# Rounds that split x, and the last round, in another order of work: a three-stage fp32 kernel on one core

### Which function is being tuned?

```python
x = attention(q, k, v)                  # 4 batches, 8 heads, 576 positions, window 64, head size 64
h = x @ w_in                            # 512 x 2048
g = where(h > 0, h, exp(min(h, 0)) - 1)
x = g @ w_out                           # 2048 x 512
logits = x @ w_gate                     # 8 experts
P = exp(logits - logits.max())
for _ in range(8):
    P /= P.sum(1, keepdims=True) + 1e-09
    P /= P.sum(0, keepdims=True) + 1e-09
    P *= N / E
out = sum(P[:, e:e+1] * (maximum(x @ w1[e], 0) @ w2[e]) for e in range(8))
```

### What was edited?

It moves work between places of the same programs. In the attention stage ACT and DVE make piece 6 of chunk 0 one step later. In the rounds that split x, ACT and DVE make pieces of x ahead of hidden splits, two pieces per window stand one place earlier (steps 5 and 6 of chunks 3 to 5), one sum of x moves from window 12 to window 11, `act_f` of the last quarter comes before `s3`, `s1` and the split in round 1 (after `s3` in round 11), `s2` moves into the next window in rounds 1 and 11, some adds into `yacc` and the copies of the gate's logits move ahead, and POOL's lo parts of weights wait in windows 12 to 14 for a split of h in place of a bank read. The last round has its down steps in the order `LAST_DOWN`, its hidden pieces in the order `LAST_PIECES`, and its last bank pair is added and stored in two halves.

```diff
+LAST_DOWN = (0, 3, 2, 5, 4, 1, 6)
+LAST_PIECES = (0, 5, 3, 2, 4, 1, 6)
...
-        for at, step in ((1, 3), (2, 4), (3, 5), (4, 6)):
+        for at, step in ((1, 3), (2, 4), (3 if cc < CHUNKS else 2, 5), (4 if cc < CHUNKS else 3, 6)):
...
-            XSUMS[w + 1][0] = [(cc, 2)]
+            if cc == CHUNKS:
+                XSUMS[w][5] = [(cc, 2)]
+            else:
+                XSUMS[w + 1][0] = [(cc, 2)]
...
-            for step, at in enumerate((0, 1, 4, 5, 6, 7, 9)):
+            for step, at in enumerate((0, 1, 4, 5, 6, 7, 9 if cc else 10)):
...
-            for quarter, step in ((H11, 1), (H22, 4), (H21, 5), (H12, 6)):
+            for quarter, step in ((H21, 5), (H22, 4), (H11, 1)):
...
+            sp.wait_ge(half_read, 1)
+            sp.dma_start(rows[:, 2, first:first + HT], yq(CHUNKS - 1, H12)[:, 0]).then_inc(stored, 16)
+            wait_y(sp, ROUNDS - 1, 6)
+            sp.dma_start(rows[:, 3, first:first + HT], yq(CHUNKS - 1, H12)[:, 1]).then_inc(stored, 16)
...
+                if w == 2:
+                    weight_sum_t3(g + 1, 1)
                 pool.wait_ge(s_lo_done, STEPS * w + 1)
...
-                if GATE_WINDOW < w <= MAX_WINDOW:
-                    pool.wait_ge(c_read, 3 * w + 2)
-                elif w >= 1:
+                if w >= 1:
                     pool.wait_ge(s_lo_done, STEPS * (w - 1) + STEPS)
...
+                if w == 2:
+                    snap_p1(r)
+                if w == FF_ROUNDS:
+                    x_piece(1)
                 if down:
                     hi(before, 3)
...
-                if w == FIRST[CHUNKS - 1]:
+                if w != FF_ROUNDS:
                     x_piece(1)
...
+                if w == FIRST[CHUNKS - 1]:
+                    x_piece(2)
+                    x_piece(3)
+                if FF_ROUNDS <= w < FF_ROUNDS + CHUNKS:
+                    x_piece(2)
                 if up and w > 0:
                     hi(r, 0)
...
+                if r == ROUNDS - 1 and step == 6:
+                    dve.wait_ge(half_done, 1)
+                    dve.wait_ge(y_read, y_count(r, step) - 1)
+                    nc.vector.tensor_tensor(acc[:, 0], d_banks(r, step)[:, 0], acc[:, 0], ALU.add).then_inc(half_read, 1)
+                    dve.wait_ge(d_done, STEPS * r + STEPS)
+                    nc.vector.tensor_tensor(acc[:, 1], d_banks(r, step)[:, 1], acc[:, 1], ALU.add).then_inc(y_read, 1)
+                    return
...
+                if w == FF_ROUNDS:
+                    add_y(before, 0)
+                    x_los(w, 1)
                 if down:
                     lo(before, 3)
                     s4(before)
...
+                if w == FIRST[CHUNKS - 1] or FF_ROUNDS < w < FF_ROUNDS + CHUNKS:
+                    x_los(w, 1)
+                gate_work(w, 1)
+                gate_work(w, 2)
                 if down:
                     lo(before, 4)
...
+                elif w == ROUNDS - 1:
+                    s3(r)
+                    s1(r)
+                    lo(r, 2)
+                    lo(r, 1)
+                    s2(r)
+                elif w == 1:
+                    act_f(r, 3)
+                    s3(r)
+                    s1(r)
+                    lo(r, 1)
...
+                    if j == 0 and half is not None:
+                        last.then_inc(half, 1)
...
-                if step >= 2:
-                    wait_y(pe, r, step - 2)
+                at = down_order(r).index(step)
+                if at >= 2:
+                    wait_y(pe, r, down_order(r)[at - 2])
                 elif r > 0:
-                    wait_y(pe, r - 1, step + STEPS - 2)
+                    wait_y(pe, r - 1, at + STEPS - 2)
...
-                        down_step(w - 1, step)
+                        down_step(w - 1, down_order(w - 1)[step])
```

128 lines of the change are left out of this document (93 added, 35 removed).

### What does the profiler show before the change?

The page is one execution under the profiler, slowest core; times in us unless marked ns, Lnnn a source line. Parts: engine busy times, 40 slices in busy tenths (PEclk is TensorE's granted clock), DMA queues, the critical chain, the costliest instruction groups (busy, mean ns, idle before and its releaser), DMA issues.

```text
span 1887.9 us, 31368 instructions
## 1 busy us (share of the span) xinstructions
PE 1861.3 (99%) x11640; PEld 1827.6 (97%) x11640; DVE 1507.5 (80%) x1834; ACT 836.6 (44%) x1401; POOL 657.9 (35%) x513
## 2 busy tenths in 40 slices
PE   8999999999999999999999999999999999999998
PEld 6688999999999999999999999999999999999998
DVE  5778777879998897877878878787788787787877
ACT  6876655656574524333334333343333333432422
POOL 6645233233433344233342433332323324233220
PEclk9999999999999999999999999999999999999999
DMA  9884766663557675666666666657666666666654
GB/s 254 289 319 158 249 213 208 218 231 115 206 191 250 236 254 197 243 226 208 219 226 216 211 226 225 224 206 245 217 222 215 222 224 208 226 227 210 215 189 151
DMA packets 96654, 414.75 MB, mean 220 GB/s; under 512 B 9576, under 2 KB 10744, under 8 KB 96504
## 3 DMA queue, kind: packets, MB, share of 16 engines
q1 hardware_dynamic: 96504, 412.74, 63.9%
HBM read 374.88 MB, written 37.82 MB: 219 GB/s over the span
## 4 chain that ended last, share of the span: by engine, by line
PE 91%; DVE 3%; issue 2%; DMA 1%; ACT 1%; POOL 1%; SPq 0%; DVEq 0%; ACTq 0%; POOLq 0%
PE ps L1350 30%; PE ps L1355 29%; PE ps L1357 29%; PE ps L1314 1%; PE ps L1330 1%; PE ps L1340 1%; DMA scratch<-k_dram 1%; DMA wraw<-moe_w_out_dram 1%; DVE xs L965 1%; DVE hb L1076 0%; DVE yacc L1103 0%; DVE ss L1008 0%; POOL scratch L584 0%; ACT ss L809 0%; PE ps L1307 0%
## 5 line engine op out<-in xcount | busy, mean ns | idle before, releaser
L809 ACT ACTIVATE ss<-hb 128x768 fp32r<-128x768 f32 x420 | 346.6, 843 | 696.3 <-DVE hb L1083 367.2
L1350 PE MATMUL ps<-xs,w1t 128*128 128x384 f32 x1680 | 563.3, 335 | 9.6 <-DVE xs L965 4.4
L1350 PE MATMUL ps<-ss,w2t 128*128 128x384 f32 x1680 | 562.2, 335 | 1.3 <-DVE ss L1008 1.0
L1355 PE MATMUL ps<-xs,w1t 128*128 128x384 f32 x1680 | 563.2, 335 | 0.0
L1357 PE MATMUL ps<-xs,w1t 128*128 128x384 f32 x1680 | 562.1, 335 | 0.0
L1355 PE MATMUL ps<-ss,w2t 128*128 128x384 f32 x1680 | 562.0, 335 | 0.0
L1357 PE MATMUL ps<-ss,w2t 128*128 128x384 f32 x1680 | 561.8, 334 | 0.0
L1103 DVE TENSOR_TENSOR yacc<-ps,yacc 128x768 f32<-128x768 f32 x396 | 377.6, 953 | 171.1 <-PE ps L1357 166.8
L1008 DVE TENSOR_TENSOR ss<-hb,ss 128x768 fp32r<-128x768 f32 x420 | 394.2, 954 | 17.1 <-ACT ss L809 12.2
L613 POOL TENSOR_TENSOR w1t<-wraw,w1t 128x512 fp32r<-128x512 f32 x140 | 188.9, 1362 | 476.9 <-DVE ss L1008 316.5
L613 POOL TENSOR_TENSOR w2t<-wraw,w2t 128x512 fp32r<-128x512 f32 x140 | 188.2, 1363 | 435.0 <-DVE hb L1031 226.4
(11 more groups left out here) (96 smaller groups left out, 1285.7 us busy)
## 6 DMA issues: line engine op xcount, KB each, us to landing
xs<-x_store SPq DMA_DIRECT2D x388, 768.0 KB, 4.3
wraw<-moe_w_dram SPq DMA_DIRECT2D x32, 1024.0 KB, 7.0
x_store<-xs SPq DMA_DIRECT2D x32, 768.0 KB, 4.6
pb<-p_store SPq DMA_DIRECT2D x24, 384.0 KB, 4.1
x_store<-w2t SPq DMA_DIRECT2D x10, 768.0 KB, 4.3
scratch<-q_dram SPq DMA_DIRECT2D x16, 288.0 KB, 5.1
scratch<-k_dram SPq DMA_DIRECT2D x16, 288.0 KB, 7.0
scratch<-v_dram SPq DMA_DIRECT2D x16, 288.0 KB, 7.4
```

Source lines behind the costliest of these rows:

```text
L809: nc.scalar.activation(ss[:, step, 0, :], hq(r, HOME[step]), ACT.Copy).then_inc(s_hi_done, 1)
L1350: nc.tensor.matmul(bank, w_parts[:, step, 0, cols], hi, start=step in FRESH and kt == 0, stop=False, skip_group_check=True)
L1355: nc.tensor.matmul(bank, w_parts[:, step, 0, cols], lo, start=False, stop=False, skip_group_check=True)
```

### How fast was the old version?

| | |
|---|---|
| median of 3 runs | 1888.43 us (1887.8 to 1891.03) |
| profiled execution, its own time | 1889.7 us |
| its span, first to last instruction | 1887.9 us |
| granted TensorE clock, mean over the span | 0.997 |
| PE busy | 1861.3 us, 99% |
| DVE, ACT, POOL busy | 1507.5, 836.6, 657.9 us |

### Faster or slower?

Faster: a run takes 0.88% less time than it did.

The changed kernel takes 1872.48 us (median of four runs, 1871.18 to 1873.49); the kernel before, beside it, 1888.99 us (four runs, 1887.8 to 1891.03). The ratio is 0.9912, with a 95% interval from 0.9900 to 0.9925. Run again later, the same code took 1871.79 us (median of five) and the ratio was 0.9913 (0.9899 to 0.9926). The forecast was 1871.8, in a range of 1866.0 to 1880.5.

What follows compares the result with a forecast made beforehand. TensorE, busy 99% of the span, bounds the kernel; only its idle stretches and clock can give time back. Gains summed to 16.6 us, from the median 1888.43 to 1871.8 (profiled 1889.7 to 1873.1); range 1866.0 to 1880.5.

Steps and rivals of the forecast that it cites:

- Attention: Attention stage: piece 6 of chunk 0 one step later ends ACT's wait for POOL's sum; gain 3.3 us, bounds 1.8 and 3.5.
- Round 2: Round 2, 6.75 us too long: earlier `act_f` and splits remove waits and the clock fall; gain 4.2, bounds 3.0 and 6.0.
- The three residues: Lateness left in round 2: up step 3 by 0.4 us, up step 4 by 0.5, up step 6 by 0.9; 1.8 stay.
- the chain on SP: Round 2's second limit: stores and waiting loads, 25.9 us; load lands at 196.5 to 197.7, PE wants it at 197.0.
- clock fall: Rounds 2 and 12: granted clock 0.95 with the longest waits, 1.8 us lost in round 2; said to go with them.
- Rounds 12 and 13: Sum moved to window 11 and earlier split remove waits; gains 2.7 and 1.4 us, bounds 1.0 to 4.4 and 0.4 to 1.8.
- Rounds 14 and 15: Earlier splits of pieces remove waits; gains 2.0 us (bounds 1.0 and 2.2) and 1.0 us (bounds 0.3 and 1.1).
- The last round: End of the run: step order 1.2 us, halved add 0.4, half store 0.4; together 2.0, bounds 1.0 and 2.6.
- half store: Last store, half of 384 KB: lands sooner by 0.8 us at most or nothing, taken as 0.4; the skill's rule gives 0.
- the waits move on: Rival: DVE still bounds rounds 12 to 14, SP's chain and the clock hold round 2; gain 9.2 us, 1879.2; chance 0.17.
- all is given back: Rival: DVE's work beside POOL shrinks and no residual comes; gain 21 us, 1867; chance 0.08.
- POOL beside the splits: Rival, rounds 12 to 14: ten added meetings with POOL per round cost DVE 8.2 us a round; 1900 us, chance 0.03.

Runs made afterwards that it cites:

- the combined version: Changed kernel with POOL's t3 of window 2 behind its wait, round 12's `snap` before the waiting `hi`, and window 12's POOL lo parts started later; 1870.25 us, ratio 0.9902.

### Why was the prediction right?

**The reading of the profile.** It took TensorE's idle stretches and slowed matmuls as all there was to gain. That held: the 18.5 us of the span are in the places named, but for 0.8 at the start, and rounds 3 to 11 and 16 to 58 don't differ.

**Attention.** Predicted 3.3, measured and undone 3.4. The one uncertainty, if the piece fits between exponentials one step later, resolved as argued.

**Round 2.** Predicted 4.2, measured 4.9. The three residues were named ahead, and together they came out as said: 1.8 us, by which the round is still longer than round 3 (30.95 against 29.12, first up step to first up step). Singly they did not. Up step 3 I had 0.4 late for POOL's t3 beside the split: it was 0.9 with the second matmul behind the wait, since the split took 1.93 and not 1.77. Up step 4 I had 0.5 late for the `snap`: 0.64 by the same count. Up step 6 I kept at 0.9, for a split of 1.77 behind a bank add, and 0.24 was left. The place of that split didn't move, but POOL's work beside it did, and the split took 1.00. I had treated a meeting with POOL as a property of the place, and it is one of the moment. That the sum fits is luck in part: three errors cancel. And 6.75 less 1.8 is 4.95, not 4.2. The prediction doesn't say where the other 0.7 goes; the only thing in it of that size is the chain on SP, whose load it had landing up to 0.7 after PE wants it. In the profiled execution of the changed kernel the chain cost nothing, and that is the term that was mis-sized. It does bind in others: in three of the nine other traces with the same order round 3 was over 29.5 us, 30.05 in one and 29.56 in two, which the prediction named as a sign against itself, and a load is what it waits for in the longest.

The 4.9 also holds about 1 us of a clock fall that need not happen: with the same long wait it stayed away once. The prediction had 1.8 us for it; TensorE's busy time shows 1.5, and the later waits took 0.5 of that back. In a run of the kernel before that is spared it, the gain would by this be about 1 us smaller.

**Rounds 12 and 13.** Predicted 2.7 and 1.4, together 4.1; measured 2.3 and 1.8, together 4.1. The two terms are off in opposite directions by 0.4, which is where the debt of DVE was put: I had round 12 shrink a little more and round 13 pay for it. The bound worked out from DVE's busy time, 32.9 us for round 12, is what the round came to (32.85), but that is luck in part: DVE was busy for 32.07 and not 32.9, and the combined version brought the round to 31.80 with the same instructions, so 32.9 was no bound. That DVE is short of room there does hold: moving the `snap` or the add alone moved the end of the two rounds by 0.03 and 0.14 us. The named residue of 0.6 for the `snap` was 0.85. That DVE is late next is shown by the same two experiments. What the forecast didn't see is why: part of DVE's 32.07 us is the meeting with POOL, and the change's own new wait for POOL made it 0.6 longer. I had passed over that wait with "run a little sooner".

**Rounds 14 and 15.** Predicted 2.0 and 1.0, measured 2.3 and 1.1. In round 14 no small wait stayed, and 29.7 us of wanted work "just fits" was right. The gain there, 2.27, lies a little above the upper bound of 2.2, and that of round 15, 1.14, above 1.1: the small gate matmuls, counted as 0.5 us in round 14, cost 0.46.

**The last round.** Predicted 2.0, measured 1.8. The order gave 1.28 for 1.2 and the halved add 0.37 for 0.4. The half store was counted at 0.4. The two profiles differ by 0.1 there, but that is within its own spread of over 1 us: the end came 2.7 to 4.1 us after the last add in the eleven runs with half stores, with a median of 3.6, and 2.9 and 3.4 in the two with a whole one. So no gain of the half store is shown; that the measured 1.8 comes so near to 2.0 is luck in part, since the changed kernel's profile has the earliest end of the eleven. For the same reason the time from the last matmul to the end, 3.9 us before, was 3.3 there (3.1 was predicted) and 3.4 to 4.7 in the ten others. The Trainium skill (DMA: Bandwidth & Descriptors, Rules for kernel authors) advises to join many small transfers into one, and says that it is under 64 KB that one pays mostly overhead. The prediction took 0 for the half store from it, though stores of 192 KB lie above that. The trace is nearer to 0 than to 0.4: the two stores of 192 KB landed in a median of 2.5 us beside 2.8 for those of 384 KB, and in other runs of the same code in up to 3.1.

**The rivals.** That the waits move on asked for the lower bounds nearly all at once (in attention it took 2.5, where the bound was 1.8); none was met. That all is given back was nearer in rounds 13 to 15 than in 2 and 12, where 3.9 us of residues stayed (30.96 us against 29.15 of round 3, and 32.85 against 30.80 of round 11). POOL beside the splits was the rival for a slower kernel. Its mechanism is real: 0.95 becomes 1.8 to 1.9 us, four lo parts go from 1.31 to 1.80 each. Its size isn't: in round 12 the instructions that ran stretched took 3.4 us more than 0.95 each before and 2.9 in the changed kernel, four of them in both, so the meetings did not grow at all. DVE's busy time there fell by 1.81 us, of which 0.95 is the sum that moved away and 0.7 an `s3` that before began inside the round's end. What the change's own new wait for POOL added in round 12 is 0.6 us, not 8. The Trainium skill (SBUF — State Buffer, Who interferes with whom) says that a VectorE instruction with two SBUF inputs and a GpSimd instruction that reads SBUF shut each other out. The rows agree with it, in what it leaves alone too: adds with one input in a bank stayed at 0.94 beside POOL.

**The base.** The sum was taken from the profiled execution (1873.1) and from the median (1871.8); the changed kernel came out at 1871.2 in its profiled execution and 1872.5 in the median. Terms and start together were 1.9 larger than summed on the first base; on the second the forecast is 0.7 off. By medians the gain is 16.5 us against 16.6 forecast, and that closeness is luck in part: single terms are off by up to 0.7, and the same code differs by some us from run to run. The two profiles show 18.5. As an estimate, 0.8 of the 2.0 between them is the start, and 0.9 the end, which in the changed kernel's profile came 2.7 us after the last add and in the eleven traces with half stores in a median of 3.6.

### What carries over to other kernels?

When a wait goes, ask which engine's queue is full in that stretch: in a round where VectorE is busy 98% of the time, taking away single waits of 0.7 to 0.9 us gained 0.03 and 0.14 us over it and the next round, while shortening VectorE's own instructions by starting GpSimd's work 5 us later, together with one of those edits, gained 1.05. Look for two-input SBUF instructions that take twice their usual time, and move the other engine's work to a stretch in which VectorE has room. Where the order in which results are finished changes, the order in which the stores wait for them has to change with it; otherwise finished results stand behind unfinished ones (2 to 3 us here: the end came 6.0 us after the last add, in the runs in order 2.7 to 4.1).

### What did the runs show of the hardware?

The clock does not fall after every long wait. TensorE was idle for 2.12 us in round 2 of the kernel before and went to the lower level (granted clock 0.95 over the round). The same wait, 2.11 us, in the experiment left it at 1.00. The instructions around it were the same, but not the waits: some 10 us earlier TensorE had been idle for 0.92 us in the one and 0.28 in the other. In round 12 it fell after 1.86 us in the kernel before and after 1.88 us in the experiment that put it back, and in attention after 1.84 and 1.85 us. The waits for keys show both as well: after 2.02 us idle at 24.32 (the experiment with the last round and its stores undone) the next attention step took 3.36 us in place of 1.94, after 2.11 us at 24.00 (the experiment with the add between the splits) 1.94. The shortest wait with a fall behind it was 1.64 us, in attention (at 38.53, the experiment with round 2 undone). Why some waits are spared stays open.

The last store is the least certain part of the run: with the same instructions it ended 2.7 to 4.1 us after the last add. So does the start: waits for the keys of 0 to 2.1 us idle in the first 45 us. Single runs of one code lay up to 8.7 us apart (the kernel before, 1885.88 to 1894.55; 4.3 for the changed kernel), which is why effects of a microsecond were read from single stretches.
